# The linear attention's state swap as one fp32 matmul instead of two rounded ones

## The chip, the cores and the metric

The kernel runs on one core of a Trainium2 chip. The metric is the time of one execution on the device, in microseconds (us), as a median over runs; lower is better. The engines of the core are TensorE (PE, matmuls into PSUM; PEld is its loading of weights), VectorE (DVE), ScalarE (ACT), GpSimd (POOL) and SyncE (SP, which here only issues DMAs). Each works through its own queue in order, and they meet at semaphores.

## The reference

Three layers follow one another: a linear attention with a complex decay per step, a mixture of experts with one expert per token, and a dense layer with a leaky rectifier. The change touches the attention alone. Its state is a complex 48 x 48 matrix for each of 32 heads (4 batches, 8 heads), carried over 768 steps:

```python
for t in range(S):
    ar, ai = (a_re_n[:, :, t, :, None], a_im_n[:, :, t, :, None])
    new_re = ar * S_re - ai * S_im
    new_im = ar * S_im + ai * S_re
    kv = np.einsum('bhd,bhe->bhde', k[:, :, t], v[:, :, t])
    S_re, S_im = (new_re + kv, new_im)
    y[:, :, t] = np.einsum('bhd,bhde->bhe', q[:, :, t], S_re)
```

The decay `a_re_n + i a_im_n` is the input scaled to a magnitude of at most 0.999. All tensors are fp32.

## The kernel before

The function `attention` works on 16 heads at a time, in two groups (`GROUPS`, a loop on each engine). A group has two stages.

In the first stage, VectorE and ScalarE form cumulative products of the decay for 12 steps at a time, scale q and k by them, and TensorE turns the results (`QT`, `KT`) so that their real and imaginary parts, 2 x 48 = 96 values, lie along the partitions. The change does not touch this stage.

The second stage walks over the 8 chunks of 96 steps. The state of the 16 heads is a tile of 96 partitions (48 real rows above 48 imaginary ones) by 768 columns. For each chunk TensorE's queue holds, in this order (the names and lines are those of the kernel before):

- for each of four units of four heads, the scores (L513, four matmuls) and k turned to lie by time (L521, four transposes). VectorE masks the scores (L437), ScalarE copies k (L282);
- the products of k and v, 16 small matmuls in two banks (L531), which VectorE adds to the state in two halves of 384 columns, giving `grown` (L449);
- the outputs: for each of 16 heads the masked scores by v (L544) and q by the state (L546). ScalarE copies them out (L294) and stores them;
- the swap (L552): a matmul of `grown` with a 96 x 96 matrix of 0, 1 and -1 gives, for each half, minus the imaginary part where the real one stood, and the real one where the imaginary one stood. VectorE then forms the new state as `grown` times the real decay (L457) plus the swapped state times the imaginary decay (L461, then L466).

The last chunk has no products, no transposes of k and no swap, so there are 7 swaps a group. A complex product needs both parts of the state on the same partition, which is what the swap is for.

The swap multiplies rounded operands (the type `float32r`). To keep the digits that the rounding drops, the state goes through in two parts: ScalarE casts `grown` to `high` (L289), VectorE subtracts it from `grown` and gives `low` (L453), and TensorE sums the matmuls of both parts in the same bank. The matrix of 0, 1 and -1 is cast as well, once, by GpSimd at the start.

The order on each engine is the order in which the code is written; there is no scheduler. TensorE's swap waits for `s_gl` (`low` is there); ScalarE's cast waits for `s_gr` (`grown` is there), VectorE's subtraction for `s_gh` (`high` is there), and L457 for `s_sw` (both halves are swapped). In VectorE's queue a chunk's L457 is followed by the mask of the next chunk's first unit, L461, the second mask, L466 and the other two masks.

One more place matters for the reading: in the experts' stage the second product, `ins = nc.tensor.matmul(psY, hT[:, b], W2[half][:, b], ...)` (L1127), is an fp32 matmul of 384 columns with 128 rows.

Of the kernel before, what the change touches and what calls it, by code (L numbers as in the profile page):

```python
# [5 lines left out]
F32 = mybir.dt.float32  # L6
F32R = mybir.dt.float32r
I32 = mybir.dt.int32
U32 = mybir.dt.uint32
ALU = mybir.AluOpType  # L10
# [21 lines left out]
GROUPS = 2  # L32
# [5 lines left out]
SMALLEST = 1e-24  # L38

def attention(nc, q, k, v, a_re, a_im, x_dram, decayed, mem, parts, psum, sem):

    B, H, S, D = q.shape
    NH = B * H // GROUPS
    NC = S // CHUNK
# [29 lines left out]
    assert 2 * NH * D <= 10 * W  # L77
    grown, turned = (temps[:D2, i * NH * D:(i + 1) * NH * D].rearrange("p (h e) -> p h e", h=NH) for i in range(2))

    high, low, swap = parts  # L80
    AT = mem("scores_masked", NH * CHUNK)[:CHUNK].rearrange("p (u h t) -> p u h t", u=NQ, h=QUAD)
    KB = mem("k_by_time", NH * D2)[:CHUNK].rearrange("p (u h d) -> p u h d", u=NQ, h=QUAD)
    xo = mem("x_out", NH * D)[:CHUNK].rearrange("p (b n) -> p b n", b=BG)
# [2 lines left out]
    least = mem("least_norm", GROUPS)  # L86
    under = mem("under_smallest", 1)
    ident = mem("identity", P)
    swap_f = mem("swap", D2)[:D2]
    causal = mem("causal", CHUNK)[:CHUNK]  # L90

    psT = psum[0:4]
# [29 lines left out]
    s_yc = sem("y_copied")  # L122
    s_G = sem("kv_ready")
    s_gr = sem("state_grown_ready")
    s_gh = sem("state_grown_high")
    s_gl = sem("state_grown_low")
    s_sw = sem("swapped_ready")
    s_st = sem("state_ready")
    s_xs = sem("x_stored")
# [15 lines left out]
    with nc.Block() as block:  # L145
        @block.gpsimd
        def _(pool):
            nc.gpsimd.memset(ident, 0.0)
            nc.gpsimd.memset(swap_f, 0.0)
            nc.gpsimd.memset(causal, 1.0)  # L150
            nc.gpsimd.memset(epsilon, 1e-6)
            nc.gpsimd.memset(ones, 1.0).then_inc(s_pool, 1)
            pool.wait_ge(s_pool, 1)
            nc.gpsimd.affine_select(out=ident, in_=ident, compare_op=ALU.not_equal, fill=1.0, base=0,
                                    pattern=[[-1, P]], channel_multiplier=1).then_inc(s_const, 1)

            nc.gpsimd.affine_select(out=swap_f, in_=swap_f, compare_op=ALU.not_equal, fill=1.0, base=-D,
                                    pattern=[[-1, D2]], channel_multiplier=1).then_inc(s_pool, 1)
            pool.wait_ge(s_pool, 2)
            nc.gpsimd.affine_select(out=swap_f, in_=swap_f, compare_op=ALU.not_equal, fill=-1.0, base=D,  # L160
                                    pattern=[[-1, D2]], channel_multiplier=1).then_inc(s_pool, 1)
            pool.wait_ge(s_pool, 3)
            nc.gpsimd.tensor_copy(swap, swap_f).then_inc(s_const, 1)

            nc.gpsimd.affine_select(out=causal, in_=causal, compare_op=ALU.is_ge, fill=0.0, base=0,
                                    pattern=[[1, CHUNK]], channel_multiplier=-1).then_inc(s_const, 1)

            with pool.Fori(0, GROUPS) as g:
                def load_values(c):

                    pool.wait_ge(s_y, g * 2 * NC + 2 * (c - 1) + START if c >= 2 else g * 2 * (NC + c - 1) + START)
                    pool.dma_start(V[:, c % 2], vv[bass.ds(g * NH, NH), c].rearrange("n t e -> t n e")).then_inc(s_vload[c % 2], 16)

                load_values(0)
                load_values(1)
                for c in range(2, NC):
                    load_values(c)
# [24 lines left out]
        def _(act):  # L202
# [6 lines left out]
            with act.Fori(0, GROUPS) as g:  # L209
# [66 lines left out]
                for t in range(NC):  # L276
                    for j in range(NQ if t < NC - 1 else 0):
                        act.wait_ge(s_kt, g * (NC - 1) * NQ + t * NQ + j + 1)

                        if t:  # L280
                            act.wait_ge(s_G, g * 2 * (NC - 1) + 2 * t)
                        nc.scalar.copy(KB[:, j], psK[j % 2]).then_inc(s_kb, 1)  # L282
                    for j in range(2 if t < NC - 1 else 0):
                        h = slice(j * HB, (j + 1) * HB)
                        act.wait_ge(s_gr, g * 2 * (NC - 1) + 2 * t + j + 1)

                        if t:
                            act.wait_ge(s_sw, g * 2 * (NC - 1) + 2 * t)
                        nc.scalar.copy(high[:, h], grown[:, h]).then_inc(s_gh, 1)  # L289

                    act.wait_ge(s_xs, g * 16 * NC + 16 * t + START)
                    for j in range(2):
                        act.wait_ge(s_y, g * 2 * NC + 2 * t + j + 1 + START)
                        nc.scalar.copy(xo[:, j * BG // 2:(j + 1) * BG // 2].rearrange("p b n -> p (b n)"),  # L294
                                       psY[j].rearrange("p h e -> p (h e)")).then_inc(s_yc, 1)
                    act.wait_ge(s_yc, g * 2 * NC + 2 * t + 2 + START)
                    act.dma_start(xv[t, :, bass.ds(g * BG, BG)], xo).then_inc(s_xs, 16)
# [3 lines left out]
        def _(dve):  # L301
            for n in (s_cum, s_kq, s_m2, s_scale, s_norm, s_mask):
                dve.sem_inc(n, START)
            with dve.Fori(0, GROUPS) as g:
# [137 lines left out]
                for t in range(NC - 1):  # L442
# [3 lines left out]
                    for j in range(2):  # L446
                        h = slice(j * HB, (j + 1) * HB)
                        dve.wait_ge(s_G, g * 2 * (NC - 1) + 2 * t + j + 1)
                        nc.vector.tensor_tensor(grown[:, h], state[:, h], psG[j], ALU.add).then_inc(s_gr, 1)  # L449
                    for j in range(2):  # L450
                        h = slice(j * HB, (j + 1) * HB)
                        dve.wait_ge(s_gh, g * 2 * (NC - 1) + 2 * t + j + 1)
                        nc.vector.tensor_tensor(low[:, h], grown[:, h], high[:, h].bitcast(F32), ALU.subtract).then_inc(s_gl, 1)  # L453
                    er, ei = (ET[:, m, :, t].unsqueeze(2).broadcast_to([D2, NH, D]) for m in range(2))

                    dve.wait_ge(s_sw, g * 2 * (NC - 1) + 2 * t + 2)
# [20 lines left out]
        def _(pe):  # L477
# [3 lines left out]
            with pe.Fori(0, GROUPS) as g:  # L481
# [24 lines left out]
                for t in range(NC):  # L506
# [40 lines left out]
                        ins.then_inc(s_y, 1)  # L547
                    if t < NC - 1:
                        for j in range(2):
                            pe.wait_ge(s_gl, g * 2 * (NC - 1) + 2 * t + j + 1)  # L550
                            for part in (high, low):
                                ins = nc.tensor.matmul(psG[j].rearrange("p h e -> p (h e)"), swap,  # L552
                                                       part[:, j * HB:(j + 1) * HB].rearrange("p h e -> p (h e)"),
                                                       start=(part is high), stop=(part is low))
                            ins.then_inc(s_sw, 1)

            pe.wait_ge(s_mask, GROUPS * NC * NQ + START)
            pe.wait_ge(s_under, 1)
# [803 lines left out]
def program(nc, q, k, v, a_re, a_im, w_skip, w_gate, w1, w2, w_in, w_out, out):  # L1362
# [10 lines left out]
    with ExitStack() as ctx:  # L1373
# [9 lines left out]
        with ExitStack() as scope:  # L1383
            arena = scope.enter_context(nc.sbuf_tensor("attention", [P, WORDS], F32))
            taken = [0]

            def take(name, words):
                at = taken[0]
                taken[0] += words
                assert taken[0] <= WORDS, (name, taken[0])  # L1390
                return arena[:, at:at + words]

            parts = [scope.enter_context(nc.sbuf_tensor(n, [2 * D, B * H // GROUPS, D], F32R))[:, :, :]
                     for n in ("state_high", "state_low")]
            parts.append(scope.enter_context(nc.sbuf_tensor("swap_rounded", [2 * D, 2 * D], F32R))[:, :])
            attention(nc, q, k, v, a_re, a_im, x_dram, decayed, take, parts, psum, sem)
            taken[0] = 0
            attention_by_step(nc, q, k, v, a_re, a_im, x_dram, decayed, take, psum, sem)

# [50 lines left out]
```

## Time and profile before

| | us |
|---|---|
| median of three runs | 1312.8 (1308.36 to 1315.85) |
| span of the profiled execution | 1304.4 |
| TensorE busy | 982.7 (75%) |
| VectorE busy | 594.6 (46%) |
| ScalarE busy | 419.6 (32%) |
| loop over chunks, first group | 158.5 to 294.0 |
| loop over chunks, second group | 452.0 to 587.5 |

The page gives the span of the profiled execution, from its first to its last instruction, and no other time for it. An answer that groups instructions has, behind the names and shapes, their count, their busy time in us and the mean of one in ns, then the engine's idle time just before them and what ended it. An answer in order of time has the start, the length in us, the engine, the line and the operation; a length holds the way through the array too, so consecutive matmuls overlap, and the pace is read from start to start.
### The profile page before, as it was taken

What the parts mean: (1) busy time and instruction counts of PE and PEld (TensorE: products, weight loads), DVE (VectorE), ACT (ScalarE), POOL (GpSimd) and SP (SyncE); (2) the same over time, 40 slices, a digit from 0 to 9 for tenths busy, and PEclk for the clock granted to TensorE, in tenths of its full rate; (3) what the DMA queues carried; (4) which work ended last, traced back from release to release, by engine and by line L of the source; (5) the groups of instructions that cost most, each with busy time, mean ns of one, the idle gap of its engine ahead of it and who ended that gap; (6) DMA issues with size and microseconds to landing.
All of it is one profiled execution on the core that took longest, in us unless ns stands there. A gap on an engine that the chain in (4) does not pass through costs nothing. (4 is left out here: it accounts for less than half of the span.)

```text
span 1304.4 us, 18838 instructions
## 1 busy us (share of the span) xinstructions
PE 982.7 (75%) x6265; PEld 912.5 (70%) x6266; DVE 594.6 (46%) x1397; ACT 419.6 (32%) x803; POOL 74.9 (6%) x111
## 2 busy tenths in 40 slices
PE   0222599990222599996389989959999999999999
PEld 0222499990222499993177767749999998999999
DVE  6999633436999633430512121143415234152341
ACT  4566522214566522212011121123314233242331
POOL 1000000000000000000011010040101101010000
PEclk9765667765665667767689999979999999999999
DMA  4112210111112010117286455130101101011000
GB/s 124 53 59 74 73 37 20 37 38 52 53 60 73 1 37 20 37 28 253 101 311 227 133 177 173 36 103 7 48 18 36 49 12 48 16 38 36 6 13 19
DMA packets 46047, 89.27 MB, mean 68 GB/s; under 512 B 4416, under 2 KB 31296, under 8 KB 45600
## 3 DMA queue, kind: packets, MB, share of 16 engines
q1 hardware_dynamic: 36128, 67.66, 15.1%
q0 software_dynamic: 4224, 12.98, 4.0%
q10 hardware_dynamic: 5632, 7.87, 1.9%
q8 instruction: 31, 0.51, 0.2%
q14 instruction: 32, 0.26, 0.1%
HBM read 72.76 MB, written 15.73 MB: 68 GB/s over the span
## 5 line engine op out<-in xcount | busy, mean ns | idle before, releaser
L494 PE MATMUL bank<-attention 128*96 128x128 f32 x384 | 79.1, 396 | 235.4 <-ACT attention L256 146.7
L494 PEld LDWEIGHTS bank<-attention 128*96 128x96 f32 x384 | 70.1, 190 | 243.4 <-ACT attention L256 153.9
L1332 PE MATMUL bank<-dense_xT,w_in_split 128*128 128x384 f32 x1152 | 208.7, 342 | 19.6 <-DVE dense_xT L1275 18.5
L1332 PEld LDWEIGHTS bank<-dense_xT,w_in_split 128*128 128x128 f32 x1152 | 205.2, 193 | 23.1 <-DVE dense_xT L1275 21.1
L1347 PE MATMUL bank<-w_out_split,dense_hT 128*128 128x384 f32 x1152 | 201.8, 335 | 0.0
L1347 PEld LDWEIGHTS bank<-w_out_split,dense_hT 128*128 128x128 f32 x1152 | 199.6, 188 | 0.0
L546 PE MATMUL bank<-attention 96*96 96x48 f32 x512 | 107.6, 300 | 0.0
L544 PE MATMUL bank<-attention 96*96 96x48 f32 x512 | 106.3, 297 | 0.0
L1283 DVE TENSOR_TENSOR leaky<-low,bank 128x384 f32<-128x384 f32 x128 | 70.6, 554 | 61.5 <-ACT low L1307 58.1
L1307 ACT ACTIVATE low<-bank 128x384 f32<-128x384 f32 x128 | 63.0, 492 | 107.8 <-PE bank L1332 107.8
L1275 DVE TENSOR_TENSOR dense_xT<-bank,dense_xT 128x384 fp32r<-128x384 f32 x24 | 12.1, 552 | 174.2 <-ACT dense_xT L1301 174.1
L546 PEld LDWEIGHTS bank<-attention 96*96 96x96 f32 x512 | 86.4, 218 | 0.0
L544 PEld LDWEIGHTS bank<-attention 96*96 96x96 f32 x512 | 85.0, 215 | 0.0
L513 PE MATMUL bank<-attention 96*96 96x96 f32 x512 | 77.0, 318 | 1.2 <-ACT attention L274 1.2
L513 PEld LDWEIGHTS bank<-attention 96*96 96x96 f32 x512 | 74.3, 234 | 3.2 <-ACT attention L256 2.0
L1175 DVE TENSOR_SCALAR expert_hT<-bank 128x128 f32<-128x128 f32 x64 | 18.7, 292 | 119.4 <-PE bank L1117 117.9
L1314 ACT COPY out<-bank 128x384 f32<-128x384 f32 x24 | 11.5, 481 | 186.1 <-PE bank L1347 186.1
L1286 DVE TENSOR_TENSOR dense_hT<-leaky,dense_hT 128x384 fp32r<-128x384 f32 x128 | 70.7, 552 | 1.3
L396 DVE TENSOR_TENSOR attention<-attention 128x192 f32<-128x192 f32 x190 | 67.8, 357 | 6.7
L1117 PEld LDWEIGHTS bank<-expert_xT,w_even 128*128 128x128 f32 x384 | 52.7, 201 | 22.5 <-issue 9.6
L1117 PEld LDWEIGHTS bank<-expert_xT,w_odd 128*128 128x128 f32 x384 | 51.2, 195 | 22.8 <-issue 11.4
L1310 ACT CAST dense_hT<-leaky 128x384 fp32r<-128x384 f32 x128 | 64.7, 506 | 6.0 <-DVE leaky L1283 5.9
(171 smaller groups left out, 1317.5 us busy)
## 6 DMA issues: line engine op xcount, KB each, us to landing
w_even<-in_moe_w SPq DMA_DIRECT2D x8, 1536.0 KB, 10.1
w_odd<-in_moe_w SPq DMA_DIRECT2D x8, 1536.0 KB, 9.2
attention<-in_a_re SPq DMA_DIRECT2D x16, 288.0 KB, 2.9
attention<-in_a_im SPq DMA_DIRECT2D x16, 288.0 KB, 3.2
attention<-in_v POOLq DMA_DIRECT2D x16, 288.0 KB, 4.8
attention<-in_k SPq DMA_DIRECT2D x16, 288.0 KB, 3.6
attention<-in_q SPq DMA_DIRECT2D x16, 288.0 KB, 3.8
x_rows<-attention ACTq DMA_DIRECT2D x16, 288.0 KB, 2.6
```

Of the source, the lines that this page charges most:

```text
L396: nc.vector.tensor_tensor(product, last.unsqueeze(1).broadcast_to([P, 2, 2, D]), a[:, :, l].unsqueeze(2).broadcast_to([P, 2, 2, D]), ALU.m ...
L494: ins = nc.tensor.transpose(psT[n % 4][:D2, i * P:(i + 1) * P], tile[:, (j % NB) * TPB + i].rearrange("p c d -> p (c d)"), ident)
L513: ins = nc.tensor.matmul(psA[j % 2][:, i], KT[:, j * QUAD + i, t], QT[:, j * QUAD + i, t], start=True, stop=True)
L544: nc.tensor.matmul(psY[j][:, i], AT[:, h // QUAD, h % QUAD], V[:, t % 2, h], start=True, stop=False)
L546: ins = nc.tensor.matmul(psY[j][:, i], QT[:, h, t], state[:, h], start=False, stop=True)
L1117: ins = nc.tensor.matmul(psH[f % 4], W1[half][:, k, f * P:(f + 1) * P], xT[:, k], start=(k == 0), stop=(k == KD - 1))
L1283: nc.vector.tensor_tensor(act_h[:, f % 3], low[:, f % 3], psH[f % 3], ALU.max).then_inc(s_act, 1)
L1286: nc.vector.tensor_tensor(hT[:, 1, f - 1], act_h[:, (f - 1) % 3], hT[:, 0, f - 1].bitcast(F32), ALU.subtract).then_inc(s_hl, 1)
L1307: nc.scalar.mul(low[:, f % 3], psH[f % 3], 0.01).then_inc(s_low, 1)
L1310: nc.scalar.copy(hT[:, 0, f - 1], act_h[:, (f - 1) % 3]).then_inc(s_hh, 1)
L1332: ins = nc.tensor.matmul(psH[f % 3], W_in[:, a, k, f * P:(f + 1) * P], xT[:, b, k], start=(k == 0 and (a, b) == SPLIT[0]), stop=(k == KD - ...
L1347: ins = nc.tensor.matmul(psO[i % 2], hT[:, a, f, i * P:(i + 1) * P], W_out[:, b, f], start=(f == 0 and (a, b) == SPLIT[0]), stop=(f == KF ...
```

## The change

The swap becomes one fp32 matmul for each half, of `grown` itself with the fp32 matrix of 0, 1 and -1. It waits for `s_gr`. ScalarE's cast, VectorE's subtraction, GpSimd's copy of the matrix, the tiles `state_high`, `state_low` and `swap_rounded` and the semaphores `s_gh` and `s_gl` go. Nothing else is moved.

```diff
@@ the constants, on GpSimd
-            nc.gpsimd.affine_select(out=swap_f, in_=swap_f, compare_op=ALU.not_equal, fill=-1.0, base=D,
-                                    pattern=[[-1, D2]], channel_multiplier=1).then_inc(s_pool, 1)
-            pool.wait_ge(s_pool, 3)
-            nc.gpsimd.tensor_copy(swap, swap_f).then_inc(s_const, 1)
+            nc.gpsimd.affine_select(out=swap, in_=swap, compare_op=ALU.not_equal, fill=-1.0, base=D,
+                                    pattern=[[-1, D2]], channel_multiplier=1).then_inc(s_const, 1)
@@ ScalarE
-                    for j in range(2 if t < NC - 1 else 0):
-                        h = slice(j * HB, (j + 1) * HB)
-                        act.wait_ge(s_gr, g * 2 * (NC - 1) + 2 * t + j + 1)
-
-                        if t:
-                            act.wait_ge(s_sw, g * 2 * (NC - 1) + 2 * t)
-                        nc.scalar.copy(high[:, h], grown[:, h]).then_inc(s_gh, 1)
-
@@ VectorE
-                    for j in range(2):
-                        h = slice(j * HB, (j + 1) * HB)
-                        dve.wait_ge(s_gh, g * 2 * (NC - 1) + 2 * t + j + 1)
-                        nc.vector.tensor_tensor(low[:, h], grown[:, h], high[:, h].bitcast(F32), ALU.subtract).then_inc(s_gl, 1)
@@ TensorE
-                            pe.wait_ge(s_gl, g * 2 * (NC - 1) + 2 * t + j + 1)
-                            for part in (high, low):
-                                ins = nc.tensor.matmul(psG[j].rearrange("p h e -> p (h e)"), swap,
-                                                       part[:, j * HB:(j + 1) * HB].rearrange("p h e -> p (h e)"),
-                                                       start=(part is high), stop=(part is low))
-                            ins.then_inc(s_sw, 1)
+                            pe.wait_ge(s_gr, g * 2 * (NC - 1) + 2 * t + j + 1)
+                            nc.tensor.matmul(psG[j].rearrange("p h e -> p (h e)"), swap,
+                                             grown[:, j * HB:(j + 1) * HB].rearrange("p h e -> p (h e)"),
+                                             start=True, stop=True).then_inc(s_sw, 1)
```

TensorE's queue around the first swap of a group, before the change; the names are the bank written and the tiles read (`attention` is the arena that holds all the attention's fp32 tiles, `grown` among them), and the rows without names are waits:

```order
L546 MATMUL bank5<-attention 96x48
L550 ISA
L552 MATMUL bank6<-state_high,swap_rounded 96x384
L552 MATMUL bank6<-state_low,swap_rounded 96x384
L550 REGISTER_ALU
L552 MATMUL bank7<-state_high,swap_rounded 96x384
L552 MATMUL bank7<-state_low,swap_rounded 96x384
L511 REGISTER_ALU
L513 MATMUL bank0<-attention 96x96 x4
```

The same place of TensorE's queue behind the change:

```order
L529 MATMUL bank5<-attention 96x48
L533 ISA
L534 MATMUL bank6<-attention 96x384
L533 REGISTER_ALU
L534 MATMUL bank7<-attention 96x384
L494 REGISTER_ALU
L496 MATMUL bank0<-attention 96x96 x4
```

Two fp32 matmuls stand where four rounded ones stood, at the same place between the last output and the next chunk's first scores.

## Rows read from the trace of the kernel before

**Rows 1.** The page: the span, and each engine's busy time
```profile
span 1304.4 us, 18838 instructions
...
PE 982.7 (75%) x6265; PEld 912.5 (70%) x6266; DVE 594.6 (46%) x1397; ACT 419.6 (32%) x803; POOL 74.9 (6%) x111
```

**Rows 2.** Busy time by stretch: the first group's loop over chunks
```profile
158.50:294.00 135.50, 135.45 (x1132) 134.15 (x1132) 51.48 (x88) 27.61 (x57) 6.86 (x7) 0.71 0.12 32
```

**Rows 3.** Groups of instructions by line, in that loop: the swap and its neighbours
```profile
L552 PE MATMUL bank<-state_high,swap_rounded 96*96 96x384 f32 x14 | 8.0, 568 | 0.0
L453 DVE TENSOR_TENSOR state_low<-attention,state_high 96x384 fp32r<-96x384 f32 x14 | 7.7, 551 | 0.8
...
L552 PE MATMUL bank<-state_low,swap_rounded 96*96 96x384 f32 x14 | 7.3, 522 | 0.0
L289 ACT CAST state_high<-attention 96x384 fp32r<-96x384 f32 x14 | 7.2, 512 | 15.9 <-DVE attention L449 15.9
...
L457 DVE TENSOR_TENSOR attention<-attention 96x768 f32<-96x768 f32 x7 | 6.7, 954 | 54.1 <-PE bank L552 54.1
```

**Rows 4.** TensorE in order of time, at the first swap
```profile
172.30 0.36 PE L544 MATMUL bank<-attention 96*96 96x48 f32 x1
172.46 0.52 PE L546 MATMUL bank<-attention 96*96 96x48 f32 x2
172.76 0.61 PE L552 MATMUL bank<-state_high,swap_rounded 96*96 96x384 f32 x1
173.18 0.52 PE L552 MATMUL bank<-state_low,swap_rounded 96*96 96x384 f32 x1
...
174.14 0.68 PE L513 MATMUL bank<-attention 96*96 96x96 f32 x3
```

**Rows 5.** TensorE by stretch: the first and the last of fourteen swaps
```profile
172.76:174.14 1.38, 1.38 (x7) 0.50 0.00 0
...
575.95:577.33 1.38, 1.38 (x7) 0.50 0.00 0
```

**Rows 6.** TensorE in order of time: the experts' second product (L1127), slow, then fast
```profile
682.55 1.45 PE L1127 MATMUL bank<-w_odd,expert_hT 128*128 128x384 f32 x2
683.83 0.84 PE L1117 MATMUL bank<-expert_xT,w_odd 128*128 128x128 f32 x6
684.51 0.81 PE L1127 MATMUL bank<-w_odd,expert_hT 128*128 128x384 f32 x2
685.15 0.83 PE L1117 MATMUL bank<-expert_xT,w_odd 128*128 128x128 f32 x6
```

**Rows 7.** Busy time and clock by stretch, first chunks of the first group
```profile
158.20:168.40 10.20, 9.87 (x117) 9.90 (x117) 4.34 (x8) 3.30 (x8) 0.00 (x0) 1.00 0.01 3
...
178.70:185.50 6.80, 6.80 (x83) 6.80 (x82) 3.52 (x7) 1.97 (x4) 0.00 (x0) 1.00 0.01 4
185.50:195.80 10.30, 10.30 (x63) 10.13 (x63) 2.44 (x4) 1.43 (x3) 0.98 (x1) 0.50 0.22 57
195.80:202.60 6.80, 6.80 (x84) 6.80 (x81) 4.56 (x8) 2.45 (x5) 0.00 (x0) 1.00 0.02 4
```

**Rows 8.** TensorE in order of time, from the second swap to the third
```profile
191.03 0.61 PE L552 MATMUL bank<-state_high,swap_rounded 96*96 96x384 f32 x1
...
192.40 1.48 PE L513 MATMUL bank<-attention 96*96 96x96 f32 x8
...
194.32 1.49 PE L513 MATMUL bank<-attention 96*96 96x96 f32 x8
...
197.01 0.84 PE L513 MATMUL bank<-attention 96*96 96x96 f32 x8
...
198.02 2.84 PE L531 MATMUL bank<-attention 96*96 96x48 f32 x32
...
209.28 0.61 PE L552 MATMUL bank<-state_high,swap_rounded 96*96 96x384 f32 x1
```

**Rows 9.** All engines in order of time, behind the first swap
```profile
175.75 0.55 DVE L437 TENSOR_TENSOR attention<-bank,attention 96x384 f32<-96x384 f32 x1 [0.41 <-PE bank L513]
...
177.97 1.17 PE L513 MATMUL bank<-attention 96*96 96x96 f32 x8
178.05 0.94 DVE L466 TENSOR_TENSOR attention<-attention 96x768 f32<-96x768 f32 x1
...
180.32 2.84 PE L531 MATMUL bank<-attention 96*96 96x48 f32 x32
```

More of the change, by code:

```diff
@@ L38, with attention @@
 SMALLEST = 1e-24
-def attention(nc, q, k, v, a_re, a_im, x_dram, decayed, mem, parts, psum, sem):
+def attention(nc, q, k, v, a_re, a_im, x_dram, decayed, mem, psum, sem):
     B, H, S, D = q.shape
@@ L78, in attention @@
     grown, turned = (temps[:D2, i * NH * D:(i + 1) * NH * D].rearrange("p (h e) -> p h e", h=NH) for i in range(2))
-    high, low, swap = parts
     AT = mem("scores_masked", NH * CHUNK)[:CHUNK].rearrange("p (u h t) -> p u h t", u=NQ, h=QUAD)
@@ L88, in attention @@
     ident = mem("identity", P)
-    swap_f = mem("swap", D2)[:D2]
+    swap = mem("swap", D2)[:D2]
     causal = mem("causal", CHUNK)[:CHUNK]
@@ L124, in attention @@
     s_gr = sem("state_grown_ready")
-    s_gh = sem("state_grown_high")
-    s_gl = sem("state_grown_low")
     s_sw = sem("swapped_ready")
@@ L148, in _ @@
             nc.gpsimd.memset(ident, 0.0)
-            nc.gpsimd.memset(swap_f, 0.0)
+            nc.gpsimd.memset(swap, 0.0)
             nc.gpsimd.memset(causal, 1.0)
@@ L155, in _ @@
                                     pattern=[[-1, P]], channel_multiplier=1).then_inc(s_const, 1)
-            nc.gpsimd.affine_select(out=swap_f, in_=swap_f, compare_op=ALU.not_equal, fill=1.0, base=-D,
+            nc.gpsimd.affine_select(out=swap, in_=swap, compare_op=ALU.not_equal, fill=1.0, base=-D,
                                     pattern=[[-1, D2]], channel_multiplier=1).then_inc(s_pool, 1)
             pool.wait_ge(s_pool, 2)
-            nc.gpsimd.affine_select(out=swap_f, in_=swap_f, compare_op=ALU.not_equal, fill=-1.0, base=D,
-                                    pattern=[[-1, D2]], channel_multiplier=1).then_inc(s_pool, 1)
-            pool.wait_ge(s_pool, 3)
-            nc.gpsimd.tensor_copy(swap, swap_f).then_inc(s_const, 1)
+            nc.gpsimd.affine_select(out=swap, in_=swap, compare_op=ALU.not_equal, fill=-1.0, base=D,
+                                    pattern=[[-1, D2]], channel_multiplier=1).then_inc(s_const, 1)
             nc.gpsimd.affine_select(out=causal, in_=causal, compare_op=ALU.is_ge, fill=0.0, base=0,
@@ L1391, in take @@
                 return arena[:, at:at + words]
[L1393 to L1396, printed above, removed]
+            attention(nc, q, k, v, a_re, a_im, x_dram, decayed, take, psum, sem)
             taken[0] = 0
```

## The prediction

> **What bounds the kernel now.** I read the page first, then busy time and granted clock by stretch, then the swap's own stretch instruction by instruction. TensorE is busy for 75% of the span [rows 1], but the change touches one stage only: the two loops over chunks, 158.5 to 294.0 us and 452.0 to 587.5 us. In the first of them TensorE is busy for 135.45 of 135.50 us, VectorE for 51.48 and ScalarE for 27.61, at a mean granted clock of 0.71 [rows 2]; the second loop is its copy. So a chunk costs what TensorE's queue costs, and nothing that another engine does there is on the path while the queue stays full. The groups of instructions say the same of the swap itself [rows 3]: TensorE sat idle for 0.0 us before the fourteen high and the fourteen low matmuls of a group, although the cast (L289) and the subtraction (L453) had to precede them, whereas VectorE waited 54.1 us in seven waits for the swap (L457). The swap is waited for and waits for nobody.
>
> **What the swap costs today.** The pieces in order of time show it [rows 4]: the four matmuls of one chunk begin at 172.76 us and the next chunk's scores at 174.14 us, so 1.38 us, of which about 0.10 us is the first one's late start (0.42 instead of 0.32 us to its successor). The granted clock is 0.50 (the 1.2 GHz level) at all fourteen swaps, of which the first and the last stand in [rows 5].
>
> **The change, part by part.**
>
> Removed: 28 casts of about 0.51 us on ScalarE and 28 subtractions of 0.55 us on VectorE (14 and 14 a group, [rows 3]), with their two semaphores. I cost this at nothing. Their cover is the outputs' 64 matmuls, which TensorE runs between the state's growth and the swap, and for which the swap stands in line anyway; the idle time of 0.0 us before the swap is the evidence. If that cover were gone, they would cost at most one cast and one subtraction a chunk, some 1.1 us, and taking them out would then gain that much; nothing in the rows has it so. The rounded swap matrix goes too, one small copy on GpSimd before TensorE has any work: nothing.
>
> Replaced: in each half, two matmuls of rounded operands, 384 columns each, become one fp32 matmul of 384 columns. The kernel has such a matmul, the expert's second one (L1127), 384 columns wide and fp32 on both sides. The trace records an fp32 matmul as two instructions, and the pair takes 683.83 - 682.55 = 1.28 us at the slow clock and 685.15 - 684.51 = 0.64 us at the fast one [rows 6]. It has 128 rows against the swap's 96; in the swap 384 rounded columns take 0.32 us, so an fp32 column costs four times a rounded one. A half goes from 2 x 0.32 = 0.64 us to 1.28 us, a chunk's swap from 1.28 to 2.56 us plus the late start of 0.10 us that stays. That is +1.28 us a chunk at the slow clock, and +0.64 us at the fast one. Seven swaps a group, two groups: 14 x 1.28 = **17.9 us**, or 14 x 0.64 = 9.0 us as the lower price. I take the slow price, because [rows 5] shows that clock at each swap and nothing that the change does comes ahead of a swap in the queue but the swap of the chunk before.
>
> What is late behind it: everything. L457 on VectorE waits for both halves, and the third unit of the next chunk's scores waits for a mask that stands behind L457. But these waits run from the swap's end, which moves as a whole. Today the mask starts at 175.75 us and takes 0.55 us, the third unit's matmuls start at 177.97 us; the state's sum starts at 178.05 us, takes 0.94 us, and the next user of it starts at 180.32 us [rows 9]. Both margins are over 1 us and stay as they are.
>
> **What the clock does to the sum.** In these loops the clock goes up and down though TensorE never rests [rows 7]: 1.00 from 178.7 to 185.5 us, 0.50 to 195.8, 1.00 to 202.6. Each of the chunks behind the first has one fast stretch of 6.8 us: it begins during the scores and ends during the outputs. A unit of scores (twelve recorded matmuls) takes 194.32 - 192.40 = 1.92 us slow and 198.02 - 197.01 = 1.01 us fast [rows 8], so a fast microsecond does 1.9 us of slow work and gives back 0.9. A chunk at the slow clock alone is 48 + 32 + 64 = 144 recorded matmuls of 0.16 us (a unit's twelve in 1.92 us, and the outputs' also come 0.16 us apart in [rows 4]) and 1.38 us of swap: 24.4 us. Less 6.8 x 0.9 = 6.1 us that is 18.3, and from swap to swap I read 209.28 - 191.03 = 18.25 us. So the account closes, and the forecast is: the same fast stretch of 6.8 us in each chunk, wherever in the chunk it falls, hence 18.25 + 1.28 = 19.5 us from swap to swap. Where the stretches fall at the two groups' ends shifts with the chunk's length: half a stretch more or less in a group is about 3 us, some 4 us for the two together, which makes the forecast's own range 14 to 22 us.
>
> A page of the Trainium skill would have it otherwise: TensorE: Matmul & The Clock Gate, "Why this matters for your kernels", says that the clock stays up as long as TensorE's stream of matmuls isn't interrupted by idle gaps. By that rule the swap would run fast and cost 9.0 us. The trace disagrees: 135.45 of 135.50 us busy, and yet 0.71 as the mean clock [rows 2].
>
> **The sum.** The profiled span is 1304.4 us [rows 1]; the median of the runs shown is 1312.8 us, so 8.4 us lie around the span. 1304.4 + 17.9 + 8.4 = **1330.7 us**, 1.4% slower.
>
> **The rivals.**
>
> First, longer fast stretches. In these chunks the engine had always worked on scores, which are fp32, before the clock rose [rows 7, 8]; it never rose behind the rounded swap alone. If it also rises behind an fp32 swap, the rise comes earlier and the stretch may last longer. The longest one that the rows show is 10.2 us, at the group's start, where the scores were fast from their first matmul [rows 7]. A chunk that got 10.2 instead of 6.8 us would gain 3.4 x 0.9 = 3.1 us. Against it: the rise came 4.7 us after the swap's start at the earliest (195.8 against 191.03), which would still be 2 us behind the end of a swap of 2.66 us, so that few chunks could have fast scores from the start. With two to four such chunks the sum is 17.9 - 6 to 12, about 1321 us. This is also the mechanism that could end on the other side: it decides at six chunks (6 x 3.1 = 18.6 us), and with all fourteen the kernel gains 43 - 18 = 25 us, 1288 us.
>
> Second, the fast clock already at the swap: 9.0 us, 1321.8 us. The fourteen swaps at 0.50 speak against it; it needs a fast stretch that begins in the outputs.
>
> Third, an fp32 matmul is only two passes, so that one of it costs what two rounded ones cost, and nothing changes: 1312.8 us. A page of the skill speaks for this: Perfetto Trace Analysis, section Engine Utilization, gives the fp32 form half of the array's output rate. [Rows 6] speak against it, with 0.64 us where 0.32 would be due; only the number of rows, 128 against 96, differs.
>
> Fourth, a fast stretch lost: if the longer swap pushes the rise so far that one chunk in a group goes without, each costs 6.1 us more, 1337 to 1343 us. The scores at the slow clock alone, 4 x 1.92 us, are long enough that all fourteen chunks have their stretch today.
>
> **How the numbers follow.** Forecast of one stretch a chunk and the slow price: 0.61. A few longer stretches: 0.22; enough of them for a gain: 0.03. The fast clock at the swap: 0.05. Two passes: 0.04. A lost stretch: 0.05. The predicted time is the forecast's, 1330.7 us. Its own range is 1327 to 1335 us; to leave out no more than 2 in 10 the range reaches down into the case of the longer stretches, 1319 us, and up to the nearer end of the lost one, 1337 us. About 0.5%, 6.6 us, is what a measurement can tell from no change here: faster by more is 0.04, within it 0.09 (two passes, and the longest of the longer stretches), slower by more 0.87.
>
> **What would show it.** In the profile after: the swap's line has 56 recorded matmuls, at 0.64 us from one to the next; the granted clock at all fourteen is 0.50; TensorE is still busy for all of each loop; swap to swap is 19.5 us; L457's wait grows by what the swap grew. If swap to swap is 19.5 us but the total isn't up by about 18, the ends of the groups took it. If it stays at 18.3 us with the swap at 2.6 us, the clock gave it back, and the stretches must be longer than 6.8 us. If TensorE shows idle time before the scores or before the state's products, the margins of [rows 9] were too thin. The forecast is wrong if fp32 costs two passes at 96 rows, or if the stretches change.

## The result

The changed kernel took 1326.11 us (median of four runs, 1325.2 to 1331.73), the kernel before 1310.58 us beside it (1307.08 to 1315.85): 15.5 us more, a ratio of 1.0129 with an interval of 1.0096 to 1.0162, or 12.6 to 21.2 us. The forecast was 1330.7 us and 17.9 us more; the time lies in the stated range of 1319 to 1337 us. The difference lies in the forecast's own range of 14 to 22 us, the time 0.9 us under its own range of 1327 to 1335 us. Ratios and their intervals leave out runs more than 1.5% above the fastest of the same kernel; medians take all runs.

The page of the profiled execution after, its span and busy times, answers to [rows 1]:

```profile
span 1330.2 us, 18729 instructions
...
PE 1006.5 (76%) x6265; PEld 917.6 (69%) x6266; DVE 579.0 (44%) x1369; ACT 404.7 (30%) x775; POOL 75.7 (6%) x110
```

VectorE and ScalarE each lost 28 instructions and about 15 us of work, TensorE gained 24 us of busy time, and the kernel became slower: the work moved from two engines that had time in these loops to the one that had none.

The groups of instructions in the first group's loop (157.97 to 305.70 us) answer to [rows 3]; L534 is the swap, L440 the multiplication by the real decay that waits for it:

```profile
L534 PE MATMUL bank<-attention 96*96 96x384 f32 x28 | 19.9, 865 | 0.0
...
L440 DVE TENSOR_TENSOR attention<-attention 96x768 f32<-96x768 f32 x7 | 6.7, 955 | 77.3 <-PE bank L534 77.3
```

There are 28 recorded matmuls a group, TensorE is still idle for 0.0 us before them, and VectorE's wait for the swap is 77.3 us instead of 54.1. TensorE in order of time around the first two swaps answers to [rows 4] and [rows 8]:

```profile
173.85 2.84 PE L534 MATMUL bank<-attention 96*96 96x384 f32 x4
176.49 1.49 PE L496 MATMUL bank<-attention 96*96 96x96 f32 x8
...
193.38 2.84 PE L534 MATMUL bank<-attention 96*96 96x384 f32 x4
```

From the swap to the next scores it is 176.49 - 173.85 = 2.64 us (forecast 2.66), from swap to swap 193.38 - 173.85 = 19.53 us (forecast 19.5). The first and the last of the fourteen swaps by stretch, as in [rows 5], show the clock that was assumed, 0.50 (the value before the DMA share); the twelve between them have it too:

```profile
173.85:176.48 2.63, 2.63 (x6) 0.50 0.30 80
...
595.40:598.03 2.63, 2.63 (x7) 0.50 0.34 95
```

And the fast and slow stretches of the first chunks, as in [rows 7]:

```profile
155.80:166.00 10.20, 9.28 (x107) 9.06 (x106) 3.32 (x6) 3.72 (x8) 0.00 (x0) 1.00 0.01 2
166.00:179.70 13.70, 13.70 (x77) 12.27 (x76) 2.44 (x4) 1.42 (x3) 0.98 (x1) 0.50 0.17 44
179.70:186.50 6.80, 6.80 (x84) 6.80 (x82) 3.54 (x6) 1.42 (x3) 0.00 (x0) 1.00 0.01 4
...
217.20:224.00 6.80, 6.80 (x83) 6.80 (x81) 4.81 (x9) 1.90 (x4) 0.00 (x0) 1.00 0.03 6
...
275.20:282.00 6.80, 6.80 (x83) 6.80 (x82) 4.83 (x10) 1.90 (x4) 0.00 (x0) 1.00 0.12 31
```

There is one fast stretch of 6.8 us in each chunk behind the first, as before; the stretches at 0.50 between them grew. The places at which the two profiled executions differ, in us from the span's start:

| | before | after | difference |
|---|---|---|---|
| first group, first scores | 158.53 | 157.97 | -0.6 |
| first swap | 172.76 | 173.85 | +1.1 |
| seventh swap | 282.32 | 291.04 | +8.7 |
| second group, first swap | 466.33 | 478.22 | +11.9 |
| seventh swap | 575.93 | 595.38 | +19.5 |
| last matmul of the attention | 587.51 | 609.79 | +22.3 |
| first transposes of the experts' stage | 598.49 | 622.08 | +23.6 |
| span | 1304.4 | 1330.2 | +25.8 |

The twelve gaps between neighbouring swaps grew from 18.27 to 19.53 us. At 1.26 us, fourteen swaps are 17.6 us. The two profiled executions lie further apart than that and further apart than the medians do, which the section on the prediction takes up.

### The profile page after: what moved, and what is told of

Same layout as the page of the kernel before. It is cut to its first block and busy times, and to the rows that moved or that the text cites. A ratio compares the mean times of both kernels' runs of the same rounds, so it can differ in the third digit from the quotient of the medians.

```text
span 1330.2 us, 18729 instructions
## 1 busy us (share of the span) xinstructions
PE 1006.5 (76%) x6265; PEld 917.6 (69%) x6266; DVE 579.0 (44%) x1369; ACT 404.7 (30%) x775; POOL 75.7 (6%) x110
## 5 line engine op out<-in xcount | busy, mean ns | idle before, releaser
L529 PE MATMUL bank<-attention 96*96 96x48 f32 x512 | 117.4, 323 | 0.0
L527 PE MATMUL bank<-attention 96*96 96x48 f32 x512 | 116.0, 320 | 0.2
L529 PEld LDWEIGHTS bank<-attention 96*96 96x96 f32 x512 | 96.2, 241 | 0.0
L527 PEld LDWEIGHTS bank<-attention 96*96 96x96 f32 x512 | 94.8, 238 | 0.5 <-issue 0.5
L440 DVE TENSOR_TENSOR attention<-attention 96x768 f32<-96x768 f32 x14 | 13.4, 955 | 153.3 <-PE bank L534 153.3
L496 PEld LDWEIGHTS bank<-attention 96*96 96x96 f32 x512 | 64.5, 206 | 13.5 <-issue 10.0
L496 PE MATMUL bank<-attention 96*96 96x96 f32 x512 | 67.5, 289 | 2.4 <-ACT attention L269 1.5
L281 ACT COPY attention<-bank 96x384 f32<-96x384 f32 x32 | 15.2, 475 | 174.5 <-PE bank L529 174.5
```

The lines of the kernel that those rows point to most:

```text
L496: ins = nc.tensor.matmul(psA[j % 2][:, i], KT[:, j * QUAD + i, t], QT[:, j * QUAD + i, t], start=True, stop=True)
L527: nc.tensor.matmul(psY[j][:, i], AT[:, h // QUAD, h % QUAD], V[:, t % 2, h], start=True, stop=False)
L529: ins = nc.tensor.matmul(psY[j][:, i], QT[:, h, t], state[:, h], start=False, stop=True)
```

## The experiments

The first four ran beside one another. The changed kernel again (e0):

> The changed kernel again, for a second trace of it and for the runs beside it. Theory (TensorE's time for the swap at the slow clock, one fast stretch of 6.8 us a chunk): 14 to 22 us above the kernel before, 19.5 us from swap to swap, the swap at a granted clock of 0.50 in all fourteen chunks. Rival (the clock gives part of it back in the chunks): under 18.5 us from swap to swap in some chunks and stretches longer than 6.8 us.

1327.1 us against 1311.48, ratio 1.0106 (1.0068 to 1.0145); swap to swap 193.46 - 173.92 = 19.54 us. Its trace repeats the one above: no stretch in a chunk behind the first is longer than 6.8 us. The theory holds, the rival doesn't.

**The removed half alone (e1).**

```diff
 for j in range(2):
     pe.wait_ge(s_gl, g * 2 * (NC - 1) + 2 * t + j + 1)
-    for part in (high, low): ...
+    nc.tensor.matmul(psG[j]..., swap_f, grown[:, j * HB:(j + 1) * HB]..., start=True, stop=True).then_inc(s_sw, 1)
```

> The fp32 swap alone: the cast on ScalarE and the subtraction on VectorE stay, and TensorE still waits for the subtraction, but multiplies the grown state; the two parts are computed and not used. Theory (the cast and the subtraction lie beside the outputs and are worth nothing): the same time as the changed kernel, within 3 us, 19.5 us from swap to swap, 0.0 us idle of TensorE before the swap. Rival (their removal was worth up to 1.1 us a chunk, and is in the result): up to 15 us slower than the changed kernel.

1329.27 us, ratio 1.0123 (1.0083 to 1.0164), against e0's 1.0106: no difference that these runs can tell. The groups in its loop show both operations back at their old durations, and the swap (L551) with 0.0 us of idle time before it:

```profile
L551 PE MATMUL bank<-attention 96*96 96x384 f32 x28 | 19.9, 865 | 0.0
L453 DVE TENSOR_TENSOR state_low<-attention,state_high 96x384 fp32r<-96x384 f32 x14 | 7.7, 550 | 0.8
L289 ACT CAST state_high<-attention 96x384 fp32r<-96x384 f32 x14 | 7.2, 512 | 15.9 <-DVE attention L449 15.9
```

So the cast and the subtraction were worth nothing that shows, in the time or in front of the swap; the change is the matmul alone.

**The same length of swap, rounded (e2).**

```diff
-for part in (high, low):
+for part in (high, low, high, low):
```

> The kernel before with each half's two rounded matmuls issued twice, the second time over the first: as many columns through TensorE as an fp32 matmul takes, of the rounded type. Theory (only TensorE's time counts): the changed kernel's time within 3 us, 19.5 us from swap to swap. Rival (the type matters, since the clock rises earlier behind an fp32 swap than behind a rounded one): up to 6 us slower than the changed kernel, with the rise never earlier than 3.4 us behind the next scores' first matmul, where the changed kernel shows 1.1 us.

1328.97 us, ratio 1.0116 (1.0078 to 1.0154): the changed kernel's time. In order of time its first two swaps begin 193.18 - 173.66 = 19.52 us apart:

```profile
173.66 0.61 PE L552 MATMUL bank<-state_high,swap_rounded 96*96 96x384 f32 x1
...
176.31 1.48 PE L513 MATMUL bank<-attention 96*96 96x96 f32 x8
177.58 0.54 PE L521 MATMUL bank<-attention 96*96 96x96 f32 x4
177.96 0.84 PE L513 MATMUL bank<-attention 96*96 96x96 f32 x8
...
193.18 0.61 PE L552 MATMUL bank<-state_high,swap_rounded 96*96 96x384 f32 x1
```

One fp32 matmul costs here what four rounded ones of its columns cost; beyond that time the type made no difference. The rival's other half fell too. Here the clock rose 1.4 us behind the first scores, at 177.7 us:

```profile
173.66:177.70 4.04, 4.04 (x19) 3.70 (x19) 0.95 (x1) 0.48 (x1) 0.98 (x1) 0.50 0.46 120
177.70:184.50 6.80, 6.80 (x83) 6.80 (x82) 4.91 (x10) 2.45 (x6) 0.00 (x0) 1.00 0.08 19
```

Behind the fp32 swap the earliest is 1.1 us in the changed kernel (275.2 against 274.13, sixth swap) and 1.0 in e0. In the kernel before it was 3.1 us, behind the fifth swap:

```profile
247.19 1.48 PE L513 MATMUL bank<-attention 96*96 96x96 f32 x8
```
```profile
247.20:250.30 3.10, 3.10 (x21) 3.10 (x20) 2.44 (x4) 0.47 (x1) 0.49 (x1) 0.50 0.72 189
250.30:257.10 6.80, 6.80 (x83) 6.80 (x82) 4.39 (x8) 2.45 (x5) 0.00 (x0) 1.00 0.02 3
```

A swap of 2.6 us brings the rise forward, rounded or not; one of 1.4 us did not. Counted from the swap's start the earliest rises lie closer together: 4.0 us here, 3.7 in the changed kernel, 4.5 before, and 3.6 in e4 below, whose swap takes 0.7 us. As far as these traces show, a longer swap stands in for scores ahead of the rise, whatever its type.

**Twice the new swap (e3).**

```diff
-nc.tensor.matmul(psG[j]..., swap, grown[:, j * HB:(j + 1) * HB]..., start=True, stop=True).then_inc(s_sw, 1)
+for _ in range(2):
+    ins = nc.tensor.matmul(psG[j]..., swap, grown[:, j * HB:(j + 1) * HB]..., start=True, stop=True)
+ins.then_inc(s_sw, 1)
```

> The changed kernel with each half's fp32 matmul issued twice, the second time over the first. Theory (slow price, one stretch of 6.8 us a chunk): 2.56 us more a chunk, 22.1 us from swap to swap, 36 us slower than the changed kernel. Rival (a longer fp32 swap makes the clock rise before the scores, and the stretch longer): the swap's second half at a clock of 1.00 in some chunks, stretches of 10.2 us there, and each such chunk 3.1 us shorter, so down to 36 - 14 x 3.1 = 7 us less than the changed kernel at the far end.

1336.53 us (1336.24 to 1336.95), ratio 1.0179 (1.0132 to 1.0226): only 9 us over the changed kernel, where 36 us of slow swap were added. Here the rival's mechanism is at work. Busy time by stretch, from the first swap on:

```profile
178.70:188.90 10.20, 10.20 (x123) 10.20 (x122) 5.62 (x10) 2.38 (x5) 0.00 (x0) 1.00 0.01 2
188.90:199.20 10.30, 10.30 (x43) 7.45 (x43) 1.05 (x2) 0.47 (x1) 0.98 (x1) 0.51 0.22 57
199.20:206.00 6.80, 6.80 (x83) 6.80 (x82) 4.75 (x9) 1.90 (x4) 0.00 (x0) 0.99 0.02 4
```

The first swap lasts from 173.17 to 178.36 us, the clock rises at 178.7, and nearly all the scores run fast. Nine of the fourteen chunks behind a swap have a stretch of 10.2 us; at 3.1 us each (the prediction's price) they give back 28 of the 36 us, which leaves 8, and 9 were measured.

**Half the old swap (e4).** The high part alone, the low part's matmul left out:

```diff
-for part in (high, low):
-    ins = nc.tensor.matmul(..., part[...], start=(part is high), stop=(part is low))
-ins.then_inc(s_sw, 1)
+nc.tensor.matmul(..., high[...], start=True, stop=True).then_inc(s_sw, 1)
```

> The kernel before without the low part's matmul: one rounded matmul a half; the cast and the subtraction stay. It leaves out what the low part adds to the swapped state. Theory (a swap costs its columns at the slow clock): 0.64 us less a chunk, 17.6 us from swap to swap, 14 x 0.64 = 9 us faster than before, stretches of 6.8 us. Rival (the swap is hidden, or priced at the fast clock): 0 to 4.5 us faster.

1304.94 us beside 1310.8, ratio 0.9965 (0.993 to 1.0): 0 to 9 us faster, in the middle 4.6. Swap to swap it is 226.66 - 209.01 = 17.65 us, as the theory has it:

```profile
209.01 0.93 PE L551 MATMUL bank<-state_high,swap_rounded 96*96 96x384 f32 x2
209.75 1.48 PE L513 MATMUL bank<-attention 96*96 96x96 f32 x8
...
226.66 0.93 PE L551 MATMUL bank<-state_high,swap_rounded 96*96 96x384 f32 x2
```

But the total doesn't settle between 9 us and the rival's 4.5; the spread of these runs, 1299 to 1318 us, is larger than the difference.

**The place of the swap (e5 to e7).** In e3 the clock came up earlier behind a longer row of wide matmuls; the question was then whether wide matmuls hold it up among the outputs, where it falls. e5, with the swap's halves behind the outputs of four and of eight heads:

```diff
 for i in range(HB):
     h = j * HB + i
+    if t < NC - 1 and h in (4, 8):
+        swap_half((4, 8).index(h))
     nc.tensor.matmul(psY[j][:, i], AT[...], V[...], start=True, stop=False)
     ins = nc.tensor.matmul(psY[j][:, i], QT[:, h, t], state[:, h], start=False, stop=True)
...
-if t < NC - 1:
-    for j in range(2):
-        pe.wait_ge(s_gr, g * 2 * (NC - 1) + 2 * t + j + 1)
-        nc.tensor.matmul(psG[j]..., swap, grown[...]..., start=True, stop=True).then_inc(s_sw, 1)
```

> The changed kernel with its two fp32 matmuls moved in TensorE's queue: the first half behind the outputs of four heads, the second behind those of eight, instead of both behind all sixteen. The same instructions. Theory (what keeps the clock down in the outputs is that nothing but 48-column matmuls runs there, and an fp32 swap of 384 columns among them keeps it up): stretches longer than 6.8 us in most chunks, each fast microsecond more giving back 0.9; at the fast clock throughout a chunk is 144 x 0.084 + 1.38 = 13.5 us, so up to 14 x 6.0 = 84 us faster than the changed kernel, and I expect 30 to 70. Rival (the place does not matter to the clock): one stretch of 6.8 us a chunk as before, the same time as the changed kernel within 5 us.

1258.52 us (1243.74 to 1265.2), ratio 0.9512 (0.9435 to 0.9589). These are the same instructions as in the changed kernel, in another order, and by the medians 52 us less than the kernel before and 68 less than the changed one, as the theory has it; by the ratio it is 64 us less than before. Busy time by stretch:

```profile
166.60:183.80 17.20, 17.20 (x99) 15.77 (x99) 4.41 (x7) 2.37 (x5) 0.98 (x1) 0.51 0.14 35
183.80:228.20 44.40, 44.40 (x492) 42.49 (x490) 19.06 (x33) 9.02 (x19) 2.93 (x3) 1.00 0.16 42
228.20:245.20 17.00, 17.00 (x97) 15.57 (x97) 4.22 (x7) 1.90 (x4) 0.98 (x1) 0.51 0.15 36
...
436.30:538.70 102.40, 101.25 (x1106) 96.33 (x1107) 43.03 (x76) 20.69 (x45) 5.88 (x6) 1.00 0.15 39
```

The second group's loop is one fast stretch up to the last chunk's outputs; in the first group the clock fell twice, each time late in the run of 48 recorded narrow matmuls (the products, then the outputs of four heads). The other twelve such runs did not end a stretch.

e6 moves the rounded swap of the kernel before to the same places, with the same lines for `high` and `low` behind `s_gl`:

> The kernel before with its four rounded matmuls moved in the same way, behind the outputs of four and of eight heads. Theory (a rounded swap does not raise the clock, and is short): the time of the kernel before within 8 us, stretches of 6.8 us, and a wait of up to 0.6 us a chunk for the subtraction, which is later than the grown state. Rival (any 384-column matmul among the outputs holds the clock): 30 us faster than before or more.

1258.78 us, ratio 0.9577 (0.9516 to 0.9639). My theory for it fell: half as much wide work holds the clock too, in stretches of up to 44 us. In the traced executions it fell four times in such runs of 48, in e5 twice.

```profile
454.90:499.30 44.40, 44.40 (x514) 44.24 (x512) 23.46 (x43) 13.59 (x28) 2.93 (x3) 1.00 0.17 42
```

e7 places e5's halves behind eight and twelve heads, `h in (8, 12)`:

> As e5, with the halves behind the outputs of eight and of twelve heads. Theory (the fp32 matmuls hold the clock only where it is still up when they come): less than e5 gives, between 10 and 50 us faster than the changed kernel, with some chunks' stretches at 6.8 us and others longer. Rival (the place does not matter): the changed kernel's time within 5 us.

1296.22 us, ratio 0.9869 (0.9803 to 0.9935), some 30 us faster than the changed kernel, with 37.6 us in a row at 0.50 and 58 us at 1.00 in the same loop:

```profile
168.60:206.20 37.60, 37.60 (x216) 35.04 (x215) 9.92 (x16) 4.58 (x10) 1.95 (x2) 0.50 0.13 32
206.20:213.00 6.80, 6.80 (x83) 6.80 (x81) 2.21 (x4) 0.95 (x2) 0.00 (x0) 0.99 0.01 4
226.70:284.70 58.00, 57.38 (x626) 54.34 (x624) 23.81 (x42) 10.64 (x23) 3.91 (x4) 1.00 0.17 43
```

The place matters, and the earlier one is better. The length of the run of narrow matmuls does not decide alone: here it is 64 ahead of the first half, and the 58 us stretch holds through four such runs.

**Shorter runs of narrow matmuls (e8 to e11).** e8 and e9 also split the products, to shorten the run of 48. In TensorE's queue, and with VectorE's masks behind the new state:

```diff
+if j == 2:
+    products(0)
...
-    mask(t + 1, 0)
...
-    mask(t + 1, 1)
...
-for j in range(2, NQ):
+for j in range(NQ):
     mask(t + 1, j)
```

> As e5 (fp32 swap among the outputs), and the products of the first half now stand behind the third unit's scores instead of behind the fourth, so that no more than 32 recorded 48-column matmuls follow one another; on VectorE the new state is summed before the next chunk's masks. In e5 the stretches still end twice in the first group, where 48 of them follow one another. Theory (long runs of 48-column matmuls are what ends a stretch): one stretch through nearly the whole of both loops, 13.4 us from swap to swap, 10 to 25 us faster than e5. Rival (the state's wait now stands in TensorE's way): TensorE idle for 0.5 us a chunk or more before the products, e5's time within 5 us.

1369.32 us, ratio 1.0443 (1.0404 to 1.0483): slower than any other. Its stretches:

```profile
167.90:181.60 13.70, 13.70 (x78) 12.57 (x77) 3.95 (x6) 1.42 (x3) 0.98 (x1) 0.51 0.14 38
181.60:188.40 6.80, 6.24 (x73) 6.04 (x72) 2.12 (x4) 1.42 (x3) 0.00 (x0) 0.99 0.08 17
188.40:229.40 41.00, 40.44 (x229) 37.26 (x229) 10.02 (x16) 4.49 (x10) 1.96 (x2) 0.50 0.11 29
```
```profile
185.54 1.56 PE L496 MATMUL bank<-attention 96*96 96x48 f32 x16 [0.56 <-ACT attention L277]
...
188.30 1.56 PE L524 MATMUL bank<-attention 96*96 96x384 f32 x2
```

The clock falls at 167.9 us, about as in e5 (166.6). Where it rises, it does so about 4 us behind a chunk's first scores, no later than in e5; but in five of the fourteen chunks behind the groups' first ones it does not rise at all. In the first group every stretch behind a rise ends after 6.8 us again, though no run of narrow matmuls is longer than 32 before the last chunk: at 188.4 us it falls at the end of the run that starts at 185.54. So the theory's mechanism fails here, and which part of the new order is to blame is not shown. The split put 16 narrow matmuls between the third and the fourth unit of scores; besides, TensorE waited for ScalarE before the second half's products, 0.56 us in each of the fourteen chunks that have them. The rival named that wait, but not the clock; both missed.

> The same order with the two rounded parts instead of the fp32 swap. Theory (at the fast clock throughout, the two differ by the swap's price there): 0.64 us a chunk less than e8, 12.8 us from swap to swap, 9 us faster than e8. Rival (the wait for the subtraction, 0.6 us a chunk among the outputs, takes that back, or the shorter swap lets the clock fall): the time of e8 or more.

1276.95 us, ratio 0.9692 (0.9627 to 0.9757). Here the second group had a fast stretch of 75 us, the first group stretches of 7 to 34 us; that is 92 us faster than e8, not 9.

```profile
484.20:559.20 75.00, 71.29 (x803) 69.70 (x802) 35.95 (x65) 19.34 (x40) 3.91 (x4) 1.00 0.14 37
```

The scores are cut in the same place as in e8, and TensorE waits 0.56 us in each chunk as there, so these two by themselves do not keep the clock down. The two differ in the swap and in when the clock rises and falls, and why the rounded swap fares so much better in this order I can't say.

e10 leaves the scores and the products whole and puts the swap's first half ahead of all outputs, `h in (0, 8)`:

> As e5, with the first half of the fp32 swap in front of the outputs and the second behind those of eight heads; the products and VectorE stay as they were. In e5 the stretches end twice in the first group, in the run of 48 recorded 48-column matmuls (products, then outputs of four heads); here no such run is longer than 32, and the scores stay in one piece, which e8 had cut. Theory (a long run of 48-column matmuls ends a stretch, an unbroken piece of wide or score matmuls begins one): one stretch through all of each loop, 13.4 us from swap to swap, 65 to 75 us faster than the kernel before, 10 to 20 us faster than e5. Rival (the ends in e5 come by chance and not from that run): e5's time, 45 to 60 us faster than before, with ends of stretches in both.

1247.54 us (1247.09 to 1248.57), ratio 0.9517 (0.9486 to 0.9548): 64 us faster than the kernel before by the medians, and 79 us faster than the changed kernel. Each loop is one fast stretch up to the last chunk's 64 outputs, among which no swap stands (there the clock falls, 6.4 and 4.3 us before the loops' ends), and the swaps lie 178.32 - 164.81 = 13.51 us apart:

```profile
156.50:258.90 102.40, 100.91 (x1101) 95.75 (x1099) 42.83 (x74) 21.26 (x45) 6.84 (x7) 1.00 0.17 42
422.70:525.10 102.40, 101.31 (x1107) 96.40 (x1108) 43.04 (x76) 20.66 (x45) 5.88 (x6) 1.00 0.15 39
```
```profile
164.81 0.85 PE L519 MATMUL bank<-attention 96*96 96x384 f32 x2
...
178.32 0.85 PE L519 MATMUL bank<-attention 96*96 96x384 f32 x2
```

From their first scores to their last output the loops take 107.2 and 106.2 us:

```profile
158.05:265.20 107.15, 106.53 (x1132) 101.42 (x1132) 42.83 (x74) 20.39 (x43) 6.84 (x7) 0.97 0.16 41
423.17:529.33 106.16, 105.54 (x1134) 100.50 (x1134) 43.04 (x76) 20.39 (x43) 5.88 (x6) 0.98 0.15 38
```

In the changed kernel they take 147.1 and 146.2 us, so that 80 us of the gain lie in them. No stretch ended inside a loop before that place, and four runs that agree speak against the rival, by which the ends come by chance. Over e5 the gain is 11 us by the medians, but e5's two quicker runs, 1243.74 and 1253.0 us, lie on either side of e10's: what e10 adds is that every run is about as quick, not a quicker best.

e11 is the rounded counterpart, halves behind two and eight heads (`h in (2, 8)`), with VectorE's loops over growth and subtraction joined so that the first low part is early:

> The rounded swap in two parts, its halves behind the outputs of two and of eight heads; VectorE forms the first half's low part before it grows the second half. The longest run of 48-column matmuls is 40. Theory (as in e10; at the fast clock a rounded swap costs 0.64 us a chunk less): 5 to 10 us faster than e10 if its stretches hold too, 12.8 us from swap to swap. Rival (with half as much wide work among the outputs the clock falls more often): e6's time, 50 us faster than before, or less.

1249.88 us (1239.53 to 1261.41), ratio 0.9561 (0.9505 to 0.9618). Its profiled execution, 1239.53 us, is the fastest of all here and has one stretch of 99 and one of 102 us in the two loops; that is 8 us less than e10, near the 9 us that 14 x 0.64 us give.

```profile
156.70:255.70 99.00, 97.48 (x1109) 96.42 (x1107) 49.98 (x88) 28.52 (x60) 6.84 (x7) 1.00 0.17 44
416.10:518.50 102.40, 100.48 (x1143) 99.26 (x1141) 50.35 (x91) 29.71 (x62) 5.87 (x6) 1.00 0.16 39
```

Its other runs take up to 22 us more. As a kernel to keep, e10 and e11 can't be told apart by the median; e10's four runs lie within 1.5 us.

## Why the prediction was right, point by point

**TensorE's queue bounds the loops; the swap waits for nobody.** Right: the idle time before the swap stayed 0.0 us, and e1 puts the two removed operations at nothing. One of the signs named was off: L457's wait (now L440) should grow by what the swap grew, 8.8 us for the seven swaps of a group, and it grew by 23.2. Without the subtractions VectorE comes to it 1.13 us earlier a chunk (7.9 us), and from the grown state on TensorE takes 0.9 us longer a chunk to come to the swap (6.4 us), since the fast stretch that begins earlier also ends earlier in the outputs. None of it is on the path.

**An fp32 matmul at four times the price of a rounded one.** Right: 2.64 us where 2.66 were worked out, with 96 rows as with 128. The rival of two passes is out.

**The slow clock at all fourteen swaps.** Right, 0.50 at each, so the price was 1.26 us a chunk and not the fast one's 0.64. The page that has the clock stay up while nothing interrupts the stream (the Trainium skill, TensorE: Matmul & The Clock Gate, "Why this matters for your kernels") is contradicted by the kernels before and after; TensorE was idle for 0.05 of 135.50 us before, at a mean clock of 0.71, and in e10 for 1.5 of 102.4 us, at 1.00; e10 differs from the changed kernel in its order alone.

**One stretch of 6.8 us a chunk.** Right for this change. The first rival named the mechanism that would have given time back, and the step that put it aside, the rise's distance from the swap, held narrowly. It took the earliest rise as 4.7 us behind the swap's start; the trace before has 4.5 (250.3 against 245.82, fifth swap), and after it came at 3.7 us, 1.1 us behind the first scores (275.2 against 274.13, sixth swap), but the stretches still ended after 6.8 us. That rival's reason was wrong in one respect: it took the fp32 type for the cause, and e2 shows the same for rounded matmuls. e3 shows the mechanism itself, with nine longer stretches.

**The margins behind the swap.** Right in most chunks, wrong in two: in the last chunk of each group TensorE stood still for 0.45 and 0.48 us before the fourth unit's scores, waiting for a mask:

```profile
297.28 0.92 PE L496 MATMUL bank<-attention 96*96 96x96 f32 x8 [0.45 <-DVE attention L424]
...
601.62 0.92 PE L496 MATMUL bank<-attention 96*96 96x96 f32 x8 [0.48 <-DVE attention L424]
```

The prediction had kept both margins as they were. The last chunk has no transposes between its scores, and there the clock rose 2.1 and 1.5 us behind the first scores, where it had taken 4.2 and 4.1 before, so the scores ran into the mask.

**The sum's surroundings.** Mis-sized. The 8.4 us that the prediction put around the span are not there: the profiled execution after took 1331.73 us with a span of 1330.2, so 1.5 us lie around it. By that the profiled execution of the kernel before took about 1306 us (an estimate) and was quicker than the three runs shown; the other 6.9 us are this difference between executions. The sum took no harm, by luck and not by the reading, because span plus 8.4 us is the median whatever the 8.4 us are made of. For the same reason the spans differ by 25.8 us, where the medians differ by 15.5. The profiled pair's 25.8 are 17.6 for fourteen swaps; about 5 in the loops beyond that, 0.9 of them the two waits for a mask and the rest at the groups' ends, where the fast stretches fell differently (in the first chunk, for one, the fast clock ended 9.9 us behind the first scores before, 8.0 us after); 1.3 between the attention and the experts; and about 2 in the stages behind them, which the change doesn't touch.

**17.9 forecast, 15.5 measured.** The forecast lies within the interval, 12.6 to 21.2 us, and e0's 15.6 agrees. Of the 4.6 us by which 1330.7 us was too much, 2.4 are this, and 2.2 are the kernel before, 1310.58 us beside the changed one where the sum had 1312.8. That the earlier rise gives back some 2 us at the groups' ends would fit, but e2, 17.5 us above its runs of the kernel before and 15.2 by the ratio, doesn't lie clearly apart from e0; this stays open.

## What to carry to other kernels

Where one engine's queue is full, count only what a change adds to that queue: two operations taken off other engines were worth nothing, and one fp32 matmul cost four rounded ones of its columns, at the clock that its place in the queue had. And the place is a choice: wide matmuls that stand behind a long run of narrow ones pay the slow clock; the same matmuls set among the narrow ones kept the clock up for nearly a whole loop (e10) and made the kernel 79 us faster than the changed one with no instruction less. No rule for a good order comes out of these runs, as e8 shows, which has the swaps among the narrow ones too and is the slowest of all: try orders and read the clock by stretch. When a kernel's clock goes up and down at full load, look at the order before the work.

## What the runs showed of the hardware that was not expected

- The granted clock falls under full load. TensorE was busy for 135.45 of 135.50 us at a mean clock of 0.71 before; in e10 the same work, with the longer swap, ran at 1.00 for 102.4 us. What differed was which matmuls followed one another. In e7 TensorE was busy for all of 37.6 us at 0.50.
- Behind the outputs it makes no difference to the clock whether a swap of 2.6 us is fp32 or rounded (e2 beside e0: at the earliest 1.4 and 1.0 us from scores to rise). Among the outputs the two were not compared at the same length: e5 and e6 lie within 1 us by the medians, e8 and e9 92 us apart.
- The spread between runs differs with the order: e10 lies within 1.5 us over four runs, e5 within 21 and e11 within 22. In e11 the quickest run has a mean granted clock of 0.881 and the slowest 0.859; that stretches ended in the slow ones is likely but not shown, since one execution of each kernel was traced.
- A small change of order can cost more than the swap does: e8, with half of the products moved between the scores and VectorE's masks moved, took 111 us more than e5, and e9, with the same moves, 18 us more than e6. No run here changed one of these moves alone, so the cause stays open.
